# The gate's sigmoid in one ACT function instead of exp on ACT with add and reciprocal on DVE, in a fused attention and expert kernel

## The chip, the cores and the metric

The kernel runs on one core of a Trainium2 chip. The metric is the device time of one execution in microseconds (us), from runs without a profile. Beside them stands one profiled execution, which is where all rows come from. The engines are PE (matrix products, with PEld for loading the stationary operand), DVE (vector), ACT (activation functions, copies), POOL (a second, slower elementwise engine) and SP (here only a DMA queue). Each engine takes its instructions strictly in order and waits on semaphores where the program says so.

## The reference, cut to what matters

```python
x = attention(q, k, v)                                  # 2 x 768 tokens, 8 heads of 64: rows of 512
x_prev = x shifted down by one token
xk = mu_k * x + (1.0 - mu_k) * x_prev
xr = mu_r * x + (1.0 - mu_r) * x_prev
k = np.maximum(xk @ w_k, 0.0)                           # 512 -> 1024
v = k * k @ w_v                                         # 1024 -> 512
r = 1.0 / (1.0 + np.exp(-(xr @ w_r)))                   # the gate, 512 wide
x = r * v
h = np.maximum(x.T @ w_tok1, 0.0) @ w_tok2              # mixing over tokens, 768 -> 256 -> 768
u = x + h.T
out = u + np.maximum(u @ w_ch1, 0.0) @ w_ch2            # 512 -> 1536 -> 512
```

All numbers are float32. The kernel splits every operand of a product into a high and a low part and makes three products of each (`three`), so a product in the reference is three matrix instructions for each tile here.

## The kernel before, in words

There are three stages. The attention stage fills the first 125 us. The expert stage (xk, xr, k, v, r and the token mixing) follows until about 324 us, and the channel stage (w_ch1, w_ch2) takes the rest. The change lies in the expert stage.

The expert stage goes over four token tiles t of 384 tokens, each in three sub-tiles s of 128. In a tile PE makes the gate's product r(t, s) for each s (`r_product`), the product with w_k in eight chunks f of 128 hidden columns (`k_product`), and for each chunk its part of the product with w_v (`v_product`). The order is written out by hand: k0 k1 k2, then v0 k3, v1 k4, v2 k5, v3 k6, v4 k7, and v5, v6, v7 with no k between them. The products r of the next tile are woven into its first chunks, and the token mixing into tile 3 (`tok2_product`, `turn_u`).

Between a k chunk and its v chunk stand four steps on two engines, `k_chunk` on both: ACT takes the relu out of PSUM (L569, semaphore k_relu), DVE squares it (L801, k_sq), ACT copies the high part (L573, k_hi), DVE makes the low part (L803, k_lo). `v_product` waits for k_lo. In between, the same two engines make the mixed inputs of the next tile: ACT scales (L532), DVE adds (L788), ACT copies the high part (L540), and POOL makes the low part (L408; in tile 0 the first ones are made by DVE, L795). Everything on ACT and DVE is in one hand-written order, so a late step holds all behind it.

The gate before: ACT evaluates exp(-r) out of PSUM into the buffer `sig` (`exp_r`, L562, semaphore r_exped), DVE adds one (L809) and takes the reciprocal (L811, r_sig). `FIRST_SIGMOID` says behind which k chunks DVE does that in tile 0 (2, 5 and 7); in the later tiles it stands behind chunks 0, 1 and 2. The product `gate` on DVE (L818) reads `sig` at the tile's end. In tile 3, DVE also adds the token mixing's result (`u_sum`, L840), PE transposes it (`turn_u`, L1100) and DVE splits it (`ut_low`, L845).

POOL prepares weights by DMA and a subtraction (L341) and shares time on the SBUF side with DVE. ACT's function tables are loaded by an instruction of their own, ACT_TABLE_LOAD, placed by the build and not in the source; the kernel before has one, at its start, for exp (L450).

Of the kernel before, what the change touches and what calls it, by code (L numbers as in the profile page):

```python
# [22 lines left out]
ALU = mybir.AluOpType  # L23
ACT = mybir.ActivationFunctionType
# [3 lines left out]
def fused_block_kernel(nc, q, k, v, mu_k, mu_r, w_k, w_v, w_r, w_tok1, w_tok2, w_ch1, w_ch2, out):  # L28
# [16 lines left out]
    TILES = B * S // TT  # L45
    ST = TT // P
# [34 lines left out]
    with ctx:  # L81
        def sem(name):
            return ctx.enter_context(nc.semaphore(name))
# [41 lines left out]
        sig = work[:, 0:ST * DM].rearrange("p (s n) -> p s n", s=ST)  # L125
# [12 lines left out]
        def x_tile(b, half, s):  # L138
# [24 lines left out]
        mu_made, shifted = sem("mu_made"), sem("shifted")  # L163
        first_mixed = sem("first_mixed")
        mix_scaled, mix_made, mix_hi, mix_lo = sem("mix_scaled"), sem("mix_made"), sem("mix_hi"), sem("mix_lo")
        r_done, r_exped, r_plus1, r_sig = sem("r_done"), sem("r_exped"), sem("r_plus1"), sem("r_sig")
        k_done, k_relu, k_sq, k_hi, k_lo = sem("k_done"), sem("k_relu"), sem("k_sq"), sem("k_hi"), sem("k_lo")
        v_done, x_made, x_hi, x_lo = sem("v_done"), sem("x_made"), sem("x_hi"), sem("x_lo")
        tok1_done, tokh_hi, tokh_lo = sem("tok1_done"), sem("tokh_hi"), sem("tokh_lo")
        tok2_done, u_made, u_turned, ut_hi, ut_lo = (sem("tok2_done"), sem("u_made"), sem("u_turned"),  # L170
                                                     sem("ut_hi"), sem("ut_lo"))
# [46 lines left out]

        FIRST_TOK2, FIRST_TURN = (3, 5, 7), (4, 6)

        FIRST_SIGMOID = (2, 5, 7)

        def tok2_bank(t, s):

# [2 lines left out]
        def r_bank(t, s):  # L227

            return bank[2 + s if t == 0 else 5]
# [216 lines left out]
        def _(act):  # L446
# [95 lines left out]
            def finish_xk(t):  # L542

                for c in range(DC):
                    mix_high(t, 1, c)
                    if c + 2 < DC:
                        mix_chunk(t, 1, c + 2)
# [6 lines left out]
                act.activation(xhl[:, n % 2, 0, :].rearrange("p (c n) -> p c n", c=DC),  # L554
                               x_tile(t // 2, t % 2, s), ACT.Copy).then_inc(x_hi, 1)

            def exp_r(t, s):
                n = ST * t + s
                act.wait_ge(r_done, n + 1)
                if t > 0:  # L560
                    act.wait_ge(x_made, n - ST + 1)
                act.activation(sig[:, s, :], r_bank(t, s)[:, :], ACT.Exp, scale=-1.0).then_inc(r_exped, 1)  # L562

            def k_chunk(t, f):
                n = FC * t + f
# [26 lines left out]
            for t in range(TILES):  # L592
                if t > 0:
                    x_high_part(t - 1, 0)
                exp_r(t, 0)
                if t == 0:
                    exp_r(0, 1)
                    exp_r(0, 2)
                else:
                    x_high_part(t - 1, 1)  # L600
                k_chunk(t, 0)
                if t > 0:
                    exp_r(t, 1)
                    x_high_part(t - 1, 2)
                k_chunk(t, 1)
                if t > 0 and t % HALVES == 0:
                    token_hidden(t // HALVES - 1)
                if t > 0:
                    exp_r(t, 2)
                k_chunk(t, 2)  # L610
                more = t + 1 < TILES
                if more:
                    mix_chunk(t + 1, 0, 0)
                for f in range(3, FC):
                    c = f - 3
                    if more and c < DC:
                        mix_high(t + 1, 0, c)
                    elif more:
                        mix_chunk(t + 1, 1, 1)
                    k_chunk(t, f)  # L620
                    if more and c < DC:
                        mix_chunk(t + 1, (c + 1) // DC, (c + 1) % DC)
                    if t + 1 == TILES and f in FIRST_TURN:
                        ut_high(0, FIRST_TURN.index(f))
                if t + 1 < TILES:
                    finish_xk(t + 1)
# [6 lines left out]
            for t in range(TILES):  # L633
                for c in range(CC):
# [6 lines left out]
                    n = CC * t + c  # L641
# [10 lines left out]
        def _(dve):  # L652
# [150 lines left out]
                dve.tensor_tensor(hid[:, n % 3, 1, :], relu[:, n % 2, :], hid[:, n % 3, 0, :].bitcast(F32),  # L803
                                  ALU.subtract).then_inc(k_lo, 1)

            def sigmoid(t, s):
                n = ST * t + s
                dve.wait_ge(r_exped, n + 1)
                dve.tensor_scalar(sig[:, s, :], sig[:, s, :], 1.0, None, ALU.add).then_inc(r_plus1, 1)  # L809
                dve.wait_ge(r_plus1, n + 1)  # L810
                dve.reciprocal(sig[:, s, :], sig[:, s, :]).then_inc(r_sig, 1)  # L811

            def gate(t, s):
                n = ST * t + s
                dve.wait_ge(v_done, FC * (t + 1))
# [37 lines left out]
            for t in range(TILES):  # L853
                if t > 0:
                    gate(t - 1, 0)
                    gate(t - 1, 1)
                    x_low_part(t - 1, 0)
                    gate(t - 1, 2)
                    x_low_part(t - 1, 1)
                k_chunk(t, 0)  # L860
                if t > 0:
                    x_low_part(t - 1, 2)
                if t > 0:
                    sigmoid(t, 0)
                k_chunk(t, 1)
                if t > 0 and t % HALVES == 0:
                    token_hidden(t // HALVES - 1)
                if t > 0:
                    sigmoid(t, 1)
                k_chunk(t, 2)  # L870
                if t > 0:
                    sigmoid(t, 2)
                else:
                    sigmoid(0, FIRST_SIGMOID.index(2))
                more = t + 1 < TILES
                if more:
                    mixes(t + 1, 0, [0])
                for f in range(3, FC):
                    c = f - 3
                    if more and c >= DC:  # L880
                        mixes(t + 1, 1, [1])
                    k_chunk(t, f)
                    if more and c < DC:
                        mixes(t + 1, (c + 1) // DC, [(c + 1) % DC])
                    if t == 0 and f in FIRST_SIGMOID:
                        sigmoid(0, FIRST_SIGMOID.index(f))
                    if t + 1 == TILES and f in FIRST_TOK2:
                        u_sum(0, FIRST_TOK2.index(f))
                    if t + 1 == TILES and f in FIRST_TURN:
                        ut_low(0, FIRST_TURN.index(f))  # L890
                if t + 1 < TILES:
                    mixes(t + 1, 1, range(2, DC))
# [29 lines left out]
        def _(pe):  # L922
# [79 lines left out]
            def r_product(t, s):  # L1002
                n = ST * t + s
                if t > 0:
                    pe.wait_ge(r_exped, n)
                for c in range(DC):
                    if t == 0:
                        pe.wait_ge(first_mixed, 5 * c + 5)
                        if s == 0:
                            weights_ready(pe, "early", SLOT_WR + c)  # L1010
                    elif s == 0:
                        pe.wait_ge(mix_lo, (2 * t - 1) * DC + c + 1)
                    cols = slice(P * s, P * s + P)
                    x = [first_xr(c, h) if t == 0 else xkr[:, 0, h, c, :] for h in range(2)]
                    ins = three(r_bank(t, s)[:, :], [x[h][:, cols] for h in range(2)],
                                [W(SLOT_WR + c, h) for h in range(2)], c == 0, c == DC - 1)
                ins.then_inc(r_done, 1)
# [25 lines left out]
            def v_product(t, f):  # L1043
                n = FC * t + f
                if t == 0:
                    weights_ready(pe, "early", SLOT_WV + f)
                if f == 0 and t > 0:
                    pe.wait_ge(x_made, ST * t)
                elif f == 0:
                    pe.wait_ge(r_exped, ST)  # L1050
                pe.wait_ge(k_lo, n + 1)
                for s in range(ST):
                    ins = three(bank[2 + s][:, :], [hid[:, n % 3, h, P * s:P * s + P] for h in range(2)],
                                [W(SLOT_WV + f, h) for h in range(2)], f == 0, f == FC - 1)
                ins.then_inc(v_done, 1)
# [17 lines left out]
            def tok2_product(t, s):  # L1073
                n = ST * t + s
                sub = n % (ST * HALVES)
                if t < HALVES:
                    weights_ready(pe, "early", SLOT_TOK2 + sub // 2)

                if t == 0:
                    pe.wait_ge(ut_lo if s else r_exped, s if s else TILES * ST)  # L1080
                elif t == 1 and s == 0:
                    pe.wait_ge(tokh_lo, TF * B)
                elif s == 2:
                    pe.wait_ge(u_made, n - 1)
                else:
                    pe.wait_ge(u_made, ST * t)
                for f in range(TF):
                    col = 256 * f + P * (sub % 2)
                    ins = three(tok2_bank(t, s)[:, :],
                                [W(SLOT_TOK2 + sub // 2, h)[:, col:col + P] for h in range(2)],  # L1090
                                [tokh[:, t // HALVES, h, f, :] for h in range(2)], f == 0, f == TF - 1)
                ins.then_inc(tok2_done, 1)
# [108 lines left out]
```

## Time and profile before

| what | value |
|---|---|
| three runs | 552.96, 550.77, 553.04 us; median 552.96 |
| the profiled execution, first to last instruction | 550.0 us (no time of its own outside the span is given) |
| median less span | 2.96 us |
| PE busy | 498.7 us, 91% of the span |
| DVE busy | 287.3 us, 52% |
| ACT busy | 177.5 us, 32% |
| POOL busy | 155.5 us, 28% |

Busy time is the time in which an engine had an instruction in work. Consecutive matrix instructions overlap, so that one of 128x512 is shown as 0.40 us long while they follow each other every 0.23 us; distances between starts tell PE's rate, the lengths do not. A bracket behind a row gives the idle time of the engine before it and what ended it.

### The profile page before, as it was taken

The page shows a single profiled execution, that of the slowest core. Times are in us where ns is not written, and L with a number is a line of the kernel's source. Part 1 is how long each engine was busy: PE and PEld are TensorE (multiplying, and loading weights), DVE is VectorE, ACT ScalarE, POOL GpSimd, SP SyncE. Part 2 cuts the span into 40 slices and gives each one's busy share as a digit, 9 for nine tenths or more (in the row PEclk, how much of TensorE's full clock was granted, in tenths as well). Part 3 has the DMA queues.
Part 4 walks back from the last instruction along what each step waited for, and adds up shares of the span by engine and source line. Part 5 has one row for each costly group of instructions (what it writes and reads, how often), then busy time and mean ns, then how long its engine had stood idle before and what let it go on. Part 6 is the DMA issues. An engine that isn't in the chain of part 4 may idle for free.

```text
span 550.0 us, 7465 instructions
## 1 busy us (share of the span) xinstructions
PE 498.7 (91%) x2640; PEld 444.3 (81%) x2640; DVE 287.3 (52%) x577; ACT 177.5 (32%) x487; POOL 155.5 (28%) x167
## 2 busy tenths in 40 slices
PE   4478686759998999999998999999999999999996
PEld 4378686658896888889887888898988898889985
DVE  5577989884769786586678442222222212222112
ACT  4436464574444325524622221111111111111110
POOL 2213667673742612202317777100000000000000
PEclk9887979798998999999999999999999999999999
DMA  9987879041630410000008878100100020001001
GB/s 173 176 198 158 213 136 212 21 130 39 182 86 0 123 30 2 1 1 0 1 3 189 206 191 216 38 1 10 48 0 2 0 58 1 0 1 57 1 0 57
DMA packets 78077, 40.77 MB, mean 74 GB/s; under 512 B 51040, under 2 KB 72544, under 8 KB 77664
## 3 DMA queue, kind: packets, MB, share of 16 engines
q1 hardware_dynamic: 65632, 27.27, 22.0%
q0 software_dynamic: 11360, 13.11, 9.1%
q8 instruction: 18, 0.29, 0.2%
q10 hardware_dynamic: 1056, 0.00, 0.1%
q14 instruction: 11, 0.09, 0.1%
HBM read 36.05 MB, written 3.15 MB: 71 GB/s over the span
## 4 chain that ended last, share of the span: by engine, by line
PE 63%; DVE 24%; ACT 5%; issue 3%; DMA 2%; SPq 1%; DVEq 0%; ACTq 0%
PE bank L925 19%; PE bank L927 19%; PE bank L926 19%; DVE work L811 5%; DVE hid L803 3%; DVE Vsum L667 3%; DVE work L801 3%; PE bank L983 2%; ACT hid L573 2%; DVE Pr L701 1%; PE bank L938 1%; DVE work L788 1%; DVE KW L690 1%; DMA Knat<-in_k 1%; DVE rsum L707 1%
## 5 line engine op out<-in xcount | busy, mean ns | idle before, releaser
L925 PE MATMUL bank<-xkr,Wa 128*128 128x384 f32 x320 | 109.1, 341 | 1.2 <-DVE xkr L795 1.2
L927 PE MATMUL bank<-xkr,Wa 128*128 128x384 f32 x320 | 107.9, 337 | 0.0
L926 PE MATMUL bank<-xkr,Wa 128*128 128x384 f32 x320 | 107.9, 337 | 0.0
L925 PE MATMUL bank<-Wa,hid 128*128 128x512 f32 x240 | 96.2, 401 | 2.9 <-DVE hid L803 2.9
L927 PE MATMUL bank<-Wa,hid 128*128 128x512 f32 x240 | 95.5, 398 | 0.0
L926 PE MATMUL bank<-Wa,hid 128*128 128x512 f32 x240 | 95.1, 396 | 0.0
L912 DVE SCALAR_TENSOR_TENSOR hid<-bank,hid 128x384 fp32r<-128x384 f32 x48 | 26.8, 557 | 111.7 <-ACT hid L648 111.7
L648 ACT ACTIVATE hid<-bank 128x384 fp32r<-128x384 f32 x48 | 23.6, 492 | 163.3 <-PE bank L927 163.3
L925 PEld LDWEIGHTS bank<-xkr,Wa 128*128 128x128 f32 x320 | 60.1, 188 | 5.1 <-DVE xkr L795 2.1
L926 PEld LDWEIGHTS bank<-xkr,Wa 128*128 128x128 f32 x320 | 60.2, 188 | 2.7
L927 PEld LDWEIGHTS bank<-xkr,Wa 128*128 128x128 f32 x320 | 60.1, 188 | 0.0
L925 PEld LDWEIGHTS bank<-Wa,hid 128*128 128x128 f32 x240 | 45.4, 189 | 11.9 <-issue 3.1
L927 PEld LDWEIGHTS bank<-Wa,hid 128*128 128x128 f32 x240 | 45.5, 190 | 11.3
L926 PEld LDWEIGHTS bank<-Wa,hid 128*128 128x128 f32 x240 | 45.5, 189 | 8.3
L471 ACT ACTIVATE Pr<-Pr,negmax 128x120 f32<-128x120 f32 x96 | 36.7, 383 | 39.2 <-DVE negmax L701 39.2
L408 POOL TENSOR_TENSOR xkr<-work,xkr 128x384 fp32r<-128x384 f32 x24 | 24.6, 1031 | 80.9 <-ACT xkr L540 80.9
L341 POOL TENSOR_TENSOR Wa<-stage,Wa 128x512 fp32r<-128x512 f32 x31 | 40.1, 1293 | 23.4 <-DMA Wa<-in_moe_w_ch 17.9
L811 DVE RECIPROCAL work<-work 128x512 f32<-128x512 f32 x12 | 40.2, 3353 | 0.4
L347 POOL TENSOR_TENSOR Pr<-Pr,rinv 128x480 f32<-128x480 f32 x21 | 20.7, 987 | 58.2 <-DVE rinv L711 57.8
L938 PE MATMUL bank<-ident,Knat 128*128 128x128 f32 x48 | 10.3, 373 | 28.8 <-ACT QD L461 16.5
L803 DVE TENSOR_TENSOR hid<-work,hid 128x384 fp32r<-128x384 f32 x32 | 25.8, 805 | 18.9 <-ACT hid L573 18.9
L801 DVE TENSOR_TENSOR work<-work 128x384 f32<-128x384 f32 x32 | 24.3, 759 | 17.7 <-ACT work L569 17.7
(107 smaller groups left out, 759.5 us busy)
## 6 DMA issues: line engine op xcount, KB each, us to landing
Wa<-in_moe_w_ch POOLq DMA_DIRECT2D x24, 256.0 KB, 3.7
stage<-in_moe_w_ch SPq DMA_DIRECT2D x24, 256.0 KB, 2.9
VW<-in_v SPq DMA_DIRECT2D x16, 240.0 KB
Knat<-in_k SPq DMA_DIRECT2D x16, 192.0 KB, 4.7
Qnat<-in_q SPq DMA_DIRECT2D x16, 192.0 KB, 6.7
Vblk<-in_v SPq DMA_DIRECT2D x4, 768.0 KB, 5.9
out_x<-X SPq DMA_DIRECT2D x12, 256.0 KB, 2.9
Wraw<-in_moe_w_k POOLq DMA_DIRECT2D x2, 1024.0 KB, 7.1
```

Source lines behind the costliest of these rows:

```text
L341: pool.tensor_tensor(W(slot, 1), stage[:, n % 2, :], W(slot, 0).bitcast(F32), ALU.subtract).then_inc(w_ready, 1)
L347: pool.tensor_tensor(Pr[j][:, :, :], Pr[j][:, :, :], rinv[:, j, :].unsqueeze(2).broadcast_to([P, GU, KC]), ALU.mult).then_inc(normed, 1)
L408: pool.tensor_tensor(xkr[:, which, 1, c, :], mixt[:, m % 2, :], xkr[:, which, 0, c, :].bitcast(F32), ALU.subtract).then_inc(mix_lo, 1)
L471: act.activation(Pr[j][:, u, :], Pr[j][:, u, :], ACT.Exp, bias=negmax[:, j, u:u + 1], scale=-1.0, accum_out=rsum[:, j, u:u + 1]).then_inc( ...
L648: act.activation(hid[:, c % 3, 0, :], bank[c % 2][:, 0:TT], ACT.Relu).then_inc(c_hi, 1)
L801: dve.tensor_tensor(relu[:, n % 2, :], relu[:, n % 2, :], relu[:, n % 2, :], ALU.mult).then_inc(k_sq, 1)
L803: dve.tensor_tensor(hid[:, n % 3, 1, :], relu[:, n % 2, :], hid[:, n % 3, 0, :].bitcast(F32), ALU.subtract).then_inc(k_lo, 1)
L811: dve.reciprocal(sig[:, s, :], sig[:, s, :]).then_inc(r_sig, 1)
L912: dve.scalar_tensor_tensor(hid[:, c % 3, 1, :], bank[c % 2][:, 0:TT], 0.0, hid[:, c % 3, 0, :].bitcast(F32), ALU.max, ALU.subtract).then_i ...
L925: pe.matmul(dst, left[0], right[0], start=first, stop=False)
L926: pe.matmul(dst, left[0], right[1], start=False, stop=False)
L927: return pe.matmul(dst, left[1], right[0], start=False, stop=last)
```

## The change: what it does

ACT evaluates Sigmoid(r) straight out of PSUM into `sig`, and the add and the reciprocal on DVE are gone, twelve of each (four tiles by three sub-tiles). The semaphore r_sig is now raised by ACT, and what waited for r_exped (PE, for the PSUM bank) waits for r_sig. The order of all other instructions stays.

```diff
-            def exp_r(t, s):
+            def sigmoid_r(t, s):
                 n = ST * t + s
                 act.wait_ge(r_done, n + 1)
                 if t > 0:
                     act.wait_ge(x_made, n - ST + 1)
-                act.activation(sig[:, s, :], r_bank(t, s)[:, :], ACT.Exp, scale=-1.0).then_inc(r_exped, 1)
+                act.activation(sig[:, s, :], r_bank(t, s)[:, :], ACT.Sigmoid).then_inc(r_sig, 1)
...
-            def sigmoid(t, s):
-                n = ST * t + s
-                dve.wait_ge(r_exped, n + 1)
-                dve.tensor_scalar(sig[:, s, :], sig[:, s, :], 1.0, None, ALU.add).then_inc(r_plus1, 1)
-                dve.wait_ge(r_plus1, n + 1)
-                dve.reciprocal(sig[:, s, :], sig[:, s, :]).then_inc(r_sig, 1)
-
...
-                if t > 0:
-                    sigmoid(t, 0)
                 k_chunk(t, 1)
                 if t > 0 and t % HALVES == 0:
                     token_hidden(t // HALVES - 1)
-                if t > 0:
-                    sigmoid(t, 1)
                 k_chunk(t, 2)
-                if t > 0:
-                    sigmoid(t, 2)
-                else:
-                    sigmoid(0, FIRST_SIGMOID.index(2))
...
-                    if t == 0 and f in FIRST_SIGMOID:
-                        sigmoid(0, FIRST_SIGMOID.index(f))
...
             def r_product(t, s):
                 n = ST * t + s
                 if t > 0:
-                    pe.wait_ge(r_exped, n)
+                    pe.wait_ge(r_sig, n)
```

Three places show what the engines now get. Lines behind 218 are numbered one lower in the changed file, and from DVE's removed function on eight lower. First, ACT at the start of tile 0: the last copies of the mixed input, and then the gate of the three sub-tiles. Before:

```order
L532 ACTIVATE work<-X,mu 128x384 [waits mix_lo]
L540 ACTIVATE xkr<-work 128x384 [waits mix_made] x2
L562 ACTIVATE work<-bank2 128x512 [waits r_done,w_ready]
L562 ACTIVATE work<-bank3 128x512 [waits r_done]
L562 ACTIVATE work<-bank4 128x512 [waits r_done]
```

After the change:

```order
L531 ACTIVATE work<-X,mu 128x384 [waits mix_lo]
L539 ACTIVATE xkr<-work 128x384 [waits mix_made] x2
L561 ACT_TABLE_LOAD [waits r_done]
L561 ACTIVATE work<-bank2 128x512 [waits w_ready]
L561 ACTIVATE work<-bank3 128x512 [waits r_done]
L561 ACTIVATE work<-bank4 128x512 [waits r_done]
L568 ACTIVATE work<-bank0 128x384 [waits k_done]
```

A second table load now stands between the last copy and the first gate, and so ahead of the relu of chunk 0 (L568). It is the only one that is added; no load stands between the later Sigmoid, Relu and Copy instructions. Second, DVE in tile 0 at chunks 5, 6 and 7 (L801 and L803 are the square and the low part of a chunk, L788 the next tile's mixing). Before:

```order
L803 TENSOR_TENSOR hid<-work,hid 128x384 [waits k_hi]
L788 SCALAR_TENSOR_TENSOR work<-X,mu,work 128x384 [waits mix_scaled]
L809 TENSOR_SCALAR work<-work 128x512 [waits r_exped]
L811 RECIPROCAL work<-work 128x512 [waits r_plus1]
L801 TENSOR_TENSOR work<-work 128x384 [waits k_relu]
L803 TENSOR_TENSOR hid<-work,hid 128x384 [waits k_hi]
L788 SCALAR_TENSOR_TENSOR work<-X,mu,work 128x384 [waits mix_scaled] x2
```

After the change:

```order
L802 TENSOR_TENSOR hid<-work,hid 128x384 [waits k_hi]
L787 SCALAR_TENSOR_TENSOR work<-X,mu,work 128x384 [waits mix_scaled]
L800 TENSOR_TENSOR work<-work 128x384 [waits k_relu]
L802 TENSOR_TENSOR hid<-work,hid 128x384 [waits k_hi]
L787 SCALAR_TENSOR_TENSOR work<-X,mu,work 128x384 [waits mix_scaled] x2
```

The square of chunk 6 now follows the mixing directly. Third, DVE in tile 3, chunks 2 and 3 and the first sum of the token mixing. Before:

```order
L801 TENSOR_TENSOR work<-work 128x384 [waits k_relu]
L803 TENSOR_TENSOR hid<-work,hid 128x384 [waits k_hi]
L809 TENSOR_SCALAR work<-work 128x512 [waits r_exped]
L811 RECIPROCAL work<-work 128x512 [waits r_plus1]
L801 TENSOR_TENSOR work<-work 128x384 [waits k_relu]
L803 TENSOR_TENSOR hid<-work,hid 128x384 [waits k_hi]
L840 TENSOR_TENSOR X<-bank,X 128x4x128 [waits tok2_done]
```

After the change:

```order
L800 TENSOR_TENSOR work<-work 128x384 [waits k_relu]
L802 TENSOR_TENSOR hid<-work,hid 128x384 [waits k_hi]
L800 TENSOR_TENSOR work<-work 128x384 [waits k_relu]
L802 TENSOR_TENSOR hid<-work,hid 128x384 [waits k_hi]
L832 TENSOR_TENSOR X<-bank,X 128x4x128 [waits tok2_done]
```

The sum (now L832), for which the transposes on PE wait, has only the two chunks ahead of it.

## Rows read from the trace of the kernel before

**Rows 1.** The page: PE's busy line, and the lines of the chain that ended last.

```profile
PE 498.7 (91%) x2640; PEld 444.3 (81%) x2640; DVE 287.3 (52%) x577; ACT 177.5 (32%) x487; POOL 155.5 (28%) x167
PE bank L925 19%; PE bank L927 19%; PE bank L926 19%; DVE work L811 5%; DVE hid L803 3%; DVE Vsum L667 3%; DVE work L801 3%; PE bank L983 2%; ACT hid L573 2%; DVE Pr L701 1%; PE bank L938 1%; DVE work L788 1%; DVE KW L690 1%; DMA Knat<-in_k 1%; DVE rsum L707 1%
```

**Rows 2.** Waits of PE, 125 to 320 us: total us, times, longest us.

```profile
PE bank L925 <- DVE hid L803: 2.9, 2, 2.6
PE bank L1100 <- DVE X L840: 1.6, 1, 1.6
...
PE bank L925 <- DVE xkr L845: 0.4, 1, 0.4
```

**Rows 3.** Stretches: us, busy time and count of each engine, granted clock, DMA.

```profile
170.70:174.30 3.60, 3.53 (x9) 2.78 (x10) 3.01 (x5) 1.69 (x5) 1.00 (x1) 0.53 0.00 0
...
174.30:545.00 370.70, 368.50 (x1821) 325.62 (x1820) 153.35 (x196) 87.13 (x170) 71.48 (x73) 1.00 0.17 44
```

**Rows 4.** Timeline of PE around v6 of tile 0: start, length, instruction.

```profile
167.73 0.40 PE L927 MATMUL bank<-Wa,hid 128*128 128x512 f32 x1
170.77 0.65 PE L925 MATMUL bank<-Wa,hid 128*128 128x512 f32 x1 [2.65 <-DVE hid L803]
...
174.49 0.40 PE L925 MATMUL bank<-Wa,hid 128*128 128x512 f32 x1
174.73 0.40 PE L926 MATMUL bank<-Wa,hid 128*128 128x512 f32 x1
```

**Rows 5.** Timeline of DVE in tile 0, chunks 2 to 7.

```profile
149.68 3.35 DVE L811 RECIPROCAL work<-work 128x512 f32<-128x512 f32 x1
...
160.43 0.56 DVE L803 TENSOR_TENSOR hid<-work,hid 128x384 fp32r<-128x384 f32 x1 [0.59 <-ACT hid L573]
...
164.22 0.56 DVE L803 TENSOR_TENSOR hid<-work,hid 128x384 fp32r<-128x384 f32 x1 [0.59 <-ACT hid L573]
...
165.71 3.35 DVE L811 RECIPROCAL work<-work 128x512 f32<-128x512 f32 x1
...
170.07 0.56 DVE L803 TENSOR_TENSOR hid<-work,hid 128x384 fp32r<-128x384 f32 x1 [0.59 <-ACT hid L573]
...
172.78 0.56 DVE L803 TENSOR_TENSOR hid<-work,hid 128x384 fp32r<-128x384 f32 x1 [0.59 <-ACT hid L573]
```

**Rows 6.** Groups by line: count, busy us, mean ns of one, idle before.

```profile
L811 DVE RECIPROCAL work<-work 128x512 f32<-128x512 f32 x12 | 40.2, 3353 | 0.4
...
L809 DVE TENSOR_SCALAR work<-work 128x512 f32<-128x512 f32 x12 | 7.6, 637 | 0.0
...
L562 ACT ACTIVATE work<-bank 128x512 f32<-128x512 f32 x12 | 6.9, 592 | 6.2 <-PE bank L927 6.2
...
L450 ACT ACT_TABLE_LOAD x1 | 1.3, 1283 | 4.2 <-DVE KT L657 4.2
```

**Rows 7.** Timeline at the start of tile 0, all engines.

```profile
139.26 1.55 ACT L562 ACTIVATE work<-bank 128x512 f32<-128x512 f32 x3
140.83 0.49 ACT L569 ACTIVATE work<-bank 128x384 f32<-128x384 f32 x1
142.01 1.31 POOL L341 TENSOR_TENSOR Wa<-stage,Wa 128x512 fp32r<-128x512 f32 x1
142.50 1.24 DVE L803 TENSOR_TENSOR hid<-work,hid 128x384 fp32r<-128x384 f32 x1 [0.59 <-ACT hid L573]
144.79 0.40 PE L925 MATMUL bank<-Wa,hid 128*128 128x512 f32 x1
```

**Rows 8.** Timeline in tile 3 at the first sum and transpose, ACT and DVE.

```profile
292.86 0.49 ACT L569 ACTIVATE work<-bank 128x384 f32<-128x384 f32 x1 [2.54 <-PE bank L927]
294.00 3.35 DVE L811 RECIPROCAL work<-work 128x512 f32<-128x512 f32 x1
297.27 0.49 DVE L801 TENSOR_TENSOR work<-work 128x384 f32<-128x384 f32 x1
...
299.24 0.68 DVE L840 TENSOR_TENSOR X<-bank,X 128x512 f32<-128x512 f32 x1
```

More of the change, by code:

```diff
@@ L165, in fused_block_kernel @@
         mix_scaled, mix_made, mix_hi, mix_lo = sem("mix_scaled"), sem("mix_made"), sem("mix_hi"), sem("mix_lo")
-        r_done, r_exped, r_plus1, r_sig = sem("r_done"), sem("r_exped"), sem("r_plus1"), sem("r_sig")
+        r_done, r_sig = sem("r_done"), sem("r_sig")
         k_done, k_relu, k_sq, k_hi, k_lo = sem("k_done"), sem("k_relu"), sem("k_sq"), sem("k_hi"), sem("k_lo")
@@ L219, in fused_block_kernel @@
         FIRST_TOK2, FIRST_TURN = (3, 5, 7), (4, 6)
-        FIRST_SIGMOID = (2, 5, 7)
         def tok2_bank(t, s):
@@ L594, in _ @@
                     x_high_part(t - 1, 0)
-                exp_r(t, 0)
+                sigmoid_r(t, 0)
                 if t == 0:
-                    exp_r(0, 1)
-                    exp_r(0, 2)
+                    sigmoid_r(0, 1)
+                    sigmoid_r(0, 2)
                 else:
@@ L602, in _ @@
                 if t > 0:
-                    exp_r(t, 1)
+                    sigmoid_r(t, 1)
                     x_high_part(t - 1, 2)
@@ L608, in _ @@
                 if t > 0:
-                    exp_r(t, 2)
+                    sigmoid_r(t, 2)
                 k_chunk(t, 2)
@@ L1049, in v_product @@
                 elif f == 0:
-                    pe.wait_ge(r_exped, ST)
+                    pe.wait_ge(r_sig, ST)
                 pe.wait_ge(k_lo, n + 1)
@@ L1079, in tok2_product @@
                 if t == 0:
-                    pe.wait_ge(ut_lo if s else r_exped, s if s else TILES * ST)
+                    pe.wait_ge(ut_lo if s else r_sig, s if s else TILES * ST)
                 elif t == 1 and s == 0:
```

## The prediction

> **What bounds the kernel now.** I read the page first. PE is busy for 498.7 of 550.0 us, and the chain that ended last gives 5% of the span, some 27 us, to the reciprocal at L811 [rows 1]. That 27 us is not what the reciprocal costs: the chain goes through whatever was latest at each step, and PE may have had other work in the same time. So the second view is what PE itself waited for in the expert stage. There DVE's work held it for 2.9 us at two v chunks (2.6 us in one piece), 1.6 us at a transpose and 0.4 us at a token product [rows 2]. From 174.3 to 545 us PE is busy for all but 2.2 of 370.7 us, at full clock [rows 3], and those 2.2 us are the smaller of these waits: nothing else there can hide a saving, and what is saved in the expert stage arrives at the end. The other 46 of the 51.3 us in which PE is not busy are no part of these waits, and the change touches none of their instructions.
>
> Third, the place of the longest wait. The starts of PE's products in tile 0 stand 0.24 us apart (174.49 and 174.73); the one at 170.77 should have come at 167.96, 0.23 us after 167.73 [rows 4]. So 2.81 us are lost, of which the bracket tells 2.65; the missing 0.16 us is the restart, which I add to each wait. After this wait the clock is granted at 0.53 of full, the lower of its two levels (1.2 of 2.4 GHz) for nearly all of the stretch [rows 3]. Nine products take 3.72 us, 170.77 to 174.49 [rows 4], where nine at 0.233 us take 2.10. The dip costs 1.62 us more.
>
> **What goes away.** DVE loses twelve reciprocals of 3353 ns and twelve adds of 637 ns, 40.2 + 7.6 = 47.8 us of its work [rows 6]. What this is worth must be read where PE waits, place by place.
>
> *Tile 0, v6.* The low parts of chunks 4 and 5 start at 160.43 and 164.22, 3.79 us apart; that of chunk 6 at 170.07, 5.85 us later, with a reciprocal of 3.35 us ahead of it [rows 5]. Without this reciprocal alone chunk 6 would come at 164.22 + 3.79 = 168.01, end at 168.57, and reach PE 0.14 us later (170.07 + 0.56 to 170.77): 168.71, still 0.75 us behind 167.96. Chunk 7 follows 2.71 us after chunk 6 [rows 5], while PE needs it 2.10 us after; 0.6 us more. What pays these 1.35 us is the other reciprocal, at 149.68, ahead of chunk 3. With its add it gives chunks 3 to 7 some 3.35 + 0.6 = 3.95 us, less the 1.4 us by which ACT starts tile 0 later (below): 2.5 us against 1.35. I therefore count the whole wait as gone, and with it the dip of the clock: 2.81 + 1.62 = 4.43 us. Because DVE's two-input instructions stretch when POOL works beside them (next paragraph), I leave 0.2 us of a new wait there; its bounds are 0 and 1.35 us.
>
> *Tile 2, a v chunk.* The second wait at L803, 2.9 - 2.65 = 0.25 us [rows 2], lies behind the three reciprocals of that tile and goes: with its restart 0.4 us.
>
> *Tile 3, the transpose.* The sum at L840 starts at 299.24, behind the square at 297.27, which had to stand behind the reciprocal of 294.00. Its relu had been there since 292.86 + 0.49 = 293.35 [rows 8]. So all could come up to 3.9 us earlier, and 1.6 us is wanted: the wait goes, 1.6 + 0.16 = 1.75 us. Here too POOL can take back some; even two instructions stretched by 0.7 us (1.24 against 0.56 [rows 5, 7]) leave 2.5 us.
>
> *Tile 3, the token product.* The 0.4 us wait for L845 [rows 2] has no reciprocal near it. It depends on how DVE falls against POOL. It may stay or go: 0 to 0.55 us, and I take the middle, 0.3.
>
> Together 4.43 + 0.4 + 1.75 + 0.3 = 6.9 us.
>
> **What is added.** One table load on ACT, at the start of tile 0. The trace's only load takes 1283 ns [rows 6]. The three Exp start at 139.26, and the relu of chunk 0 follows at 140.83, without a gap [rows 7]. The load pushes it by 1.28 us, and by some 0.1 us of lost overlap: to 142.2. The low part of chunk 0 started 1.67 us after the relu, at 142.50, and took 1.24 us because POOL's subtraction ran from 142.01 to 143.32; it ended 0.42 us behind that one [rows 7]. Now it starts near 143.9 and ends between 144.4 (0.56 us, undisturbed) and 145.1 (1.24 us again). With the 0.14 us to PE, v0 starts between 144.6 and 145.25, where it stood at 144.79 [rows 7]. Cost 0 to 0.5 us; 0.3 taken, which is too short to lower the clock if the rows are a guide: the waits of 0.25, 0.4 and 1.6 us lie in a stretch that has full clock throughout [rows 2, 3]. If the cover, PE's products k1 and k2, were not there, all of 1.4 us would show.
>
> No row shows a Sigmoid. Its nearest row is Exp on the same tile from the same bank, 592 ns [rows 6]; the other bound is the reciprocal's 3353 ns, the one row in which an iterative function is evaluated on this tile. I take 592, since what changes is a function of the same engine with the same operands. In tiles 1 to 3 ACT has idle time ahead of its relus (2.54 us in the row shown [rows 8]), so that even some tenths more would not show.
>
> The Trainium skill speaks against the change here: "ScalarE: Activation LUTs", section "What ACT_TABLE_LOAD costs", says that a switch to another set of functions costs the load of about 1283 ns and about 1380 ns for draining, 2.66 us in total. By it the sum would be about 1.4 us smaller. The trace's 1283 ns agrees with the first part, and its only load lies at the start, where no row can show the second.
>
> **The sum.** 6.9 - 0.3 (v0) - 0.2 (v6, v7) = 6.4 us. The profiled span goes from 550.0 to 543.6; with the 2.96 us by which the median stands over the span, 552.96 becomes 546.5 us, 1.2% less. A measurement here tells some 0.5% (2.8 us) from no change.
>
> **The rivals.**
> *The load holds ACT for twice its own time* (it waits until ACT has run empty, and the gates wait behind it). As a bound from the row, another 1.3 us. The relu then comes at 143.5, k2 waits for the bank that it frees, and v0 behind that; PE loses the 1.3 us almost fully, since its cover is used up. Gain 6.4 - 1.3 = 5.1: 547.9 us. For it: ACT comes to the load straight from its last copies, where the trace's one load had an idle ACT ahead of it (4.2 us [rows 6]), so that this load may meet a full engine for the first time. Against it: the three Exp behind those copies start without a gap [rows 7]. No row decides; 30%. By the Trainium skill's figure for draining, in the section named above, this case would be the rule.
>
> *The wait at v6 shrinks but stays, or the clock dips all the same.* DVE's first chunks collide with POOL's subtractions, chunk 3 comes as late as before, and v6 and v7 wait 1.35 us; or the waits at v0, close behind those at the first k products, bring the clock down once, 1.6 us. Gain 6.4 - 1.15 - 1.6 = 3.65 if both, 5.25 or 4.8 if one: 547.7 to 549.3 us. With the slow load as well it is 2.4 us, within 0.5%. For it: DVE instructions stretched to twice their length beside POOL [rows 7]; against it: 2.5 us of room where 1.35 is needed, and full clock behind the shorter waits. 13%.
>
> *Slower: a Sigmoid costs ACT much more than an Exp.* Place: the three gates ahead of the relu of chunk 0. Each us more per gate delays it by three. At the reciprocal's 3353 ns that is 3 x 2.76 = 8.3 us on PE, with a dip of 1.6 us, against a gain of 6.4: 550.0 + 3.5 + 2.96 = 556.5 us. It decides from (6.4 - 1.6)/3 = 1.6 us more, a Sigmoid of 2.2 us. Nothing in the rows speaks for it. 3%.
>
> **How the numbers follow.** My forecast, one load at its own price and the waits gone, has 54%: 546.5 us. Its own range is 545.7 (no new wait at v0, v6, v7, and the token product's wait gone: 7.2 us) to 547.7 (v6 and v7 at 1.35). The slow load has 30% at 547.9, the dip or the late chunk 13% at 547.7 to 549.3, the slow Sigmoid 3%. For 8 in 10 the range reaches up to 549.0. Downwards it reaches to 543.8, because the runs before lie between 550.77 and 553.04 around one profile, and a median may fall 2.2 us lower. Faster by over 0.5%: the forecast, the slow load and most of the third case, 0.88. Within 0.5%: 0.09. Slower: 0.03.
>
> **What would show it.** In the changed profile: a second ACT_TABLE_LOAD of about 1283 ns at 139.4 us, the first Sigmoid straight behind it or 1.3 us later, and each about 592 ns; v0 of tile 0 at about 145; no wait of PE for the low part at v6, the nine products there in 2.1 us, and full granted clock in all of tile 0; no wait ahead of the transposes. PE's waits at these places, now 4.9 us [rows 2], should be under 1 us. I am wrong if the relu of chunk 0 is later than 143 us, if v6 still waits over 1 us, or if the clock falls once more in the expert stage.

## The result

The changed kernel takes 544.65 us (median of four runs, 543.93 to 545.79) where the kernel before takes 551.87 us (four runs on the same chips, 550.03 to 553.04): 7.2 us less, ratio 0.9874 with a 95% interval of 0.9841 to 0.9907. The profiled execution has a span of 542.0 us and took 543.93 us as a run; 8.0 us less span than before.

The page of the changed kernel, its busy line and the chain by engine, beside [rows 1]; the last line is the chain by engine in the kernel before:

```profile
PE 496.6 (92%) x2640; PEld 444.0 (82%) x2640; DVE 235.7 (43%) x553; ACT 180.1 (33%) x488; POOL 157.1 (29%) x167
...
PE 80%; DVE 11%; ACT 3%; issue 2%; DMA 2%; SPq 1%; DVEq 0%; ACTq 0%
```

```profile
PE 63%; DVE 24%; ACT 5%; issue 3%; DMA 2%; SPq 1%; DVEq 0%; ACTq 0%
```

DVE has lost 51.6 us of busy time and over half of its share of the chain, and the span has lost 8.0. The waits of PE from 125 to 320 us, which answer to [rows 2] (line numbers have moved: L802 makes the low part of a chunk, L794 the low part of the mixed input of tile 0):

```profile
PE bank L907 <- DVE xkr L794: 0.8, 1, 0.8
PE bank L907 <- DVE hid L802: 0.7, 1, 0.7
```

The wait of 2.65 us is gone, and so are those for the transposes and for the token product. What is new is 0.7 us at v0 of tile 0. The wait for the mixed input was there before, too, and longer:

```profile
PE bank L925 <- DVE xkr L795: 1.2, 2, 1.0
```

From v0 to the start of the channel stage PE is busy all the time, at full granted clock; columns as in [rows 3]:

```profile
144.07:315.65 171.58, 171.58 (x828) 150.06 (x829) 73.91 (x112) 68.23 (x132) 66.95 (x67) 1.00 0.25 65
```

The starts of PE's products cut the execution into pieces, and the pieces tell more than the run times, which scatter by 2 to 3 us. All in us; the last piece ends with the span.

| piece, by starts of PE's products | before | after | difference |
|---|---|---|---|
| span's start to k0 of tile 0 | 136.61 | 135.62 | -0.99 |
| k0 to v0 of tile 0 | 8.18 | 8.45 | +0.27 |
| v0 to the first r of tile 1 | 31.81 | 27.39 | -4.42 |
| tile 1 | 46.34 | 46.17 | -0.17 |
| tile 2 | 46.65 | 46.20 | -0.45 |
| tile 3, to the first channel product | 54.02 | 51.82 | -2.20 |
| channel stage to the end | 226.39 | 226.35 | -0.04 |

The expert stage (k0 to the first channel product) went from 187.00 to 180.03 us, 6.97 us less. The 0.99 us ahead of it belong to the attention stage, which both kernels have alike: over the ten traces of this study k0 starts between 135.5 and 138.6 us, whichever kernel it is, and the channel stage takes 226.3 to 226.5 us in each. So the expert stage is the measure for what follows. Not all of its gain is the change's: 0.66 us of it lie between k0 and the product of k0 at which PE last waits for the mixed input (2.71 us before, 2.05 after), ahead of anything that the change touches, and over the ten traces this piece goes from 1.65 to 2.77 us. Some 6.3 us are left for the change in this trace, and 5.7 by the same reckoning in its second one (below).

Two readings of the new place, at the start of tile 0. The timeline of ACT:

```profile
137.18 0.52 ACT L539 ACTIVATE xkr<-work 128x384 fp32r<-128x384 f32 x1 [0.27 <-DVE work L787]
137.72 1.28 ACT L561 ACT_TABLE_LOAD   x1
139.01 1.57 ACT L561 ACTIVATE work<-bank 128x512 f32<-128x512 f32 x3
140.46 0.51 ACT L568 ACTIVATE work<-bank 128x384 f32<-128x384 f32 x1
```

The load takes its 1.28 us, begins 0.02 us after the last copy ends, and the first Sigmoid begins 0.01 us after it. There is no time for draining to be seen. The three Sigmoids take 1.57 us together, where the three Exp took 1.55 [rows 7]. By groups, mean ns of one:

```profile
L561 ACT ACTIVATE work<-bank 128x512 f32<-128x512 f32 x12 | 7.0, 599 | 12.4 <-PE bank L909 12.4
```

599 ns for a Sigmoid, 592 for an Exp [rows 6]. The other reading is what follows on DVE, POOL and PE:

```profile
141.00 1.77 DVE L800 TENSOR_TENSOR work<-work 128x384 f32<-128x384 f32 x1 [2.71 <-ACT work L568]
141.04 1.30 POOL L340 TENSOR_TENSOR Wa<-stage,Wa 128x512 fp32r<-128x512 f32 x1
...
143.36 0.56 DVE L802 TENSOR_TENSOR hid<-work,hid 128x384 fp32r<-128x384 f32 x1 [0.59 <-ACT hid L572]
...
144.07 0.47 PE L907 MATMUL bank<-Wa,hid 128*128 128x512 f32 x1 [0.69 <-DVE hid L802]
```

The square of chunk 0 comes so late that it meets a subtraction on POOL, and it ends at 142.77, 0.43 us after POOL. The same happened before to the low part of this chunk, 0.42 us after POOL [rows 7]. The Trainium skill, "SBUF — State Buffer", section "Who interferes with whom", says that a DVE instruction with two SBUF inputs contends with an instruction of GpSimd (here POOL) that reads SBUF, and that the port pair which they share is an exclusive lock; the lengths in these rows agree. By the starts the square was 0.04 us ahead of POOL and ended behind it all the same, so the profile's starts do not tell for certain who comes first.

### The profile page after: what moved, and what is told of

It is laid out like the page before. It is cut to its first block, busy times and chain, and to the rows that moved or that the text cites. A ratio compares the mean times of both kernels' runs of the same rounds, so it can differ in the third digit from the quotient of the medians.

```text
span 542.0 us, 7442 instructions
## 1 busy us (share of the span) xinstructions
PE 496.6 (92%) x2640; PEld 444.0 (82%) x2640; DVE 235.7 (43%) x553; ACT 180.1 (33%) x488; POOL 157.1 (29%) x167
## 4 chain that ended last, share of the span: by engine, by line
PE 80%; DVE 11%; ACT 3%; issue 2%; DMA 2%; SPq 1%; DVEq 0%; ACTq 0%
PE bank L907 24%; PE bank L909 24%; PE bank L908 24%; DVE Vsum L666 3%; PE bank L965 2%; DMA Knat<-in_k 2%; PE bank L920 2%; DVE Pr L700 1%; DVE KW L689 1%; DVE rsum L706 1%; PE bank L946 1%; ACT Pr L470 1%; PE bank L955 1%; PE bank L1082 1%; DVE Kmax L684 1%
## 5 line engine op out<-in xcount | busy, mean ns | idle before, releaser
L340 POOL TENSOR_TENSOR Wa<-stage,Wa 128x512 fp32r<-128x512 f32 x31 | 41.2, 1329 | 22.3 <-DMA Wa<-in_moe_w_ch 17.1
L920 PEld LDWEIGHTS bank<-ident,Knat 128*128 128x128 f32 x48 | 7.6, 191 | 29.8 <-ACT QD L460 17.4
L946 PE MATMUL bank<-KW,QD 128*128 128x128 f32 x192 | 28.2, 295 | 1.5 <-DVE KW L692 1.5
```

Source lines behind the costliest of these rows:

```text
L340: pool.tensor_tensor(W(slot, 1), stage[:, n % 2, :], W(slot, 0).bitcast(F32), ALU.subtract).then_inc(w_ready, 1)
L920: ins = pe.transpose(b[:, P * m:P * m + P], Knat[z][:, 3 * i + m, :], ident[:, :])
L946: ins = pe.matmul(bank[2 + (z + j) % 2][:, P * u:P * u + P], QD[z][:, i, :], KW[z][:, i, :], start=True, stop=True)
```

## The experiments

Two theories stood against each other. A: only the places count where PE waited for DVE; the reciprocal is worth nothing elsewhere. B: each of the twelve reciprocals, with its add, gives its share. Beside them stood the question what the table load costs, and whether the wait at v6 had the cause that the prediction gave it. Ratios are to the kernel before on the same chip; that one took 552.39 us (19 runs) beside the first four kernels and 551.37 us (31 runs) beside the last four. The ratios with their intervals are those on record; for the last three kernels the quotient of the two medians lies 0.002, or 1.1 us, nearer to 1.

**The changed kernel again**, for comparison.

> The changed kernel once more, beside the others on one chip. Both theories: about 7 us less than the kernel before, as in its first runs (544.65 against 551.87 us). In its trace PE should again wait once in the expert stage for the low part of chunk 0 (0.69 us in the first trace, 0.86 us with the restart) and nowhere else from 140 us on.

Measured: 545.69 us, ratio 0.9878 (0.9854 to 0.9901). The expert stage takes 180.29 us. PE's waits, 125 to 320 us:

```profile
PE bank L907 <- DVE hid L802: 0.9, 1, 0.9
PE bank L907 <- DVE xkr L794: 0.5, 1, 0.5
PE bank L1082 <- DVE X L832: 0.3, 1, 0.3
```

The wait at v0 is there again, 0.9 us; a small one at a transpose in tile 3 has come, which the first trace did not have.

**The table load earlier.**

```diff
+            act.activation(warm[:, :], warm[:, :], ACT.Sigmoid)
             act.wait_ge(x_high, NG + 2)
             act.wait_ge(mu_made, 2)
```

> One Sigmoid on a scratch column stands ahead of the next wait on ACT, before the mixed input of tile 0 is begun, so that the table load falls into ACT's idle time there (1.59 us in the trace of the kernel before). Theory A (the load delays the relu of chunk 0 and so v0): the wait of 0.69 us goes, and the time is 0.86 us less than that of the changed kernel, near 543.8 us. Rival (the wait comes from POOL's subtraction stretching the square of chunk 0, 1.77 us long, and not from the load): the wait stays at 0.5 us or more and the time does not move.

Measured: 545.43 us, ratio 0.9874 (0.9847 to 0.9901): not to be told from the change by its time, so that the time alone would suit the rival; theory A's 543.8 us lie just below its interval (543.9 to 546.9). The trace decides. In it the load fills ACT's idle time ahead of tile 0, and PE has one wait left, for the mixed input. ACT's timeline, and the waits of PE:

```profile
131.62 1.28 ACT L584 ACT_TABLE_LOAD   x1
132.92 0.20 ACT L584 ACTIVATE warm<-warm 128x1 f32<-128x1 f32 x1
133.03 1.11 ACT L531 ACTIVATE work<-X,mu 128x384 f32<-128x384 f32 x2
```

```profile
PE bank L908 <- DVE xkr L795: 1.0, 1, 1.0
```

The wait at v0 is gone, though DVE's low part of chunk 0 was again stretched by POOL, to 1.27 us. So the load made the wait, and the collision alone does not. What it costs is read from the product at which PE last waits for the mixed input, in the kernel before, in the changed kernel's first trace and here:

```profile
139.32 0.44 PE L925 MATMUL bank<-xkr,Wa 128*128 128x384 f32 x1 [0.97 <-DVE xkr L795]
```

```profile
137.67 0.44 PE L907 MATMUL bank<-xkr,Wa 128*128 128x384 f32 x1 [0.84 <-DVE xkr L794]
```

```profile
139.03 0.44 PE L908 MATMUL bank<-xkr,Wa 128*128 128x384 f32 x1 [0.97 <-DVE xkr L795]
```

From there to v0 it takes 5.47 us before (144.79 - 139.32) and as much here (144.50 - 139.03), but 6.40 us in the changed kernel (144.07 - 137.67) and 6.62 in its second trace. So the load costs PE 0.93 and 1.15 us where it stands in the change, a little more than the 0.86 of theory A. The expert stage shows less of it, 179.48 us against 180.03 and 180.29, since PE waited longer for the mixed input here, and 0.45 us of the difference to the second trace lie in tile 3. In the time a gain of that size cannot be seen.

**Sigmoid in tile 0 alone, and in tiles 1 to 3 alone.** Both use the same edit, with `BY_ACT = (0,)` or `(1, 2, 3)`; `gate` then waits for ACT or DVE accordingly.

```diff
-                act.activation(sig[:, s, :], r_bank(t, s)[:, :], ACT.Exp, scale=-1.0).then_inc(r_exped, 1)
+                if t in BY_ACT:
+                    act.activation(sig[:, s, :], r_bank(t, s)[:, :], ACT.Sigmoid).then_inc(r_exped, 1)
+                else:
+                    act.activation(sig[:, s, :], r_bank(t, s)[:, :], ACT.Exp, scale=-1.0).then_inc(r_exped, 1)
...
             def sigmoid(t, s):
+                if t in BY_ACT:
+                    return
...
```

> Sigmoid on ACT in tile 0 alone; tiles 1 to 3 have exp on ACT with add and reciprocal on DVE as before (a third table load at the start of tile 1). Theory A (only the places count where PE waited): the wait of 2.65 us at v6 and the half clock behind it go, 4.43 us, less 0.86 us at v0: 3.6 us less than before; the waits in tiles 2 and 3 stay (0.2, 1.6 and 0.4 us). Rival B (each reciprocal with its add, taken from DVE, gives its share of the 7.2 us): 3/12 of it, 1.8 us less.

Measured: 546.79 us, ratio 0.9901 (0.9866 to 0.9936), that is 5.5 us less, 3.5 to 7.4; the 3.6 us of theory A lie at the lower end. The expert stage takes 182.89 us, 4.1 less than before. PE's waits (L1111 is the transpose, L856 the token product's input):

```profile
PE bank L1111 <- DVE X L851: 1.5, 1, 1.5
PE bank L936 <- DVE hid L808: 1.0, 2, 0.8
...
PE bank L936 <- DVE xkr L856: 0.4, 1, 0.4
```

The waits of tiles 2 and 3 stand as in [rows 2]; v6 of tile 0 waits no more, and v0 waits 0.8 us.

> The complement: tile 0 as before, Sigmoid on ACT in tiles 1 to 3. Theory A: the wait of 2.65 us at v6 of tile 0 and the half clock stay; those of tiles 2 and 3 go, 0.4 + 1.75 + 0.55 = 2.7 us less than before, and the table load, now at the start of tile 1, costs nothing since ACT has room there. Rival B: 9/12 of 7.2 us, 5.4 us less.

Measured: 551.01 us, ratio 0.9964 (0.9938 to 0.9990), 2.0 us less, 0.5 to 3.4. The expert stage takes 184.33 us, 2.67 less. PE's waits, and the stretch behind the longest of them:

```profile
PE bank L936 <- DVE hid L808: 3.3, 2, 2.6
...
PE bank L936 <- ACT work L574: 0.2, 1, 0.2
```

```profile
172.60:177.40 4.80, 4.74 (x14) 3.72 (x15) 4.18 (x6) 2.59 (x6) 1.30 (x1) 0.64 0.00 0
```

The wait of 2.6 us at v6 and the fall of the clock behind it are there; all of tile 3's waits are gone. Three tiles of four were changed here, for 2.0 us (2.7 in the expert stage); the one tile of the run above gave 5.5 (4.1). Theory B wanted 5.4 here and 1.8 in the run above; both intervals leave it out. No wait of PE follows the table load that each of the two kernels adds at the start of tile 1. The gains of the expert stage nearly add up (4.1 + 2.7 = 6.8, against 7.0), but a single trace is good to about 1 us only: tile 0, whose instructions are those of the kernel before, takes 33.04 us from v0 to the first r of tile 1 here, against 31.81, with 0.7 us of a wait at v3 that the trace before does not have.

**Sigmoid in tile 1 alone**, `BY_ACT = (1,)`.

> Sigmoid on ACT in tile 1 alone, where PE waited for nothing; the other tiles as before (table loads at the start of tile 1 and of tile 2). Theory A: no change, 0.0 us, and the same waits of PE as before. Rival B (each reciprocal gives its share): 3/12 of 7.2 us, 1.8 us less.

Measured: 551.18 us, ratio 0.9996 (0.9972 to 1.0021): no change, and 1.8 us is outside the interval. Tile 1 takes 46.17 us, against 46.34. And yet the expert stage of this trace is 1.6 us shorter than before. Tile 3, whose instructions are those of the kernel before, is 2.1 us shorter (51.94 against 54.02), while tile 0 took 0.6 us longer from k0. PE has no wait for the transposes in tile 3, and none for the token product, so that the waits were not the same as before, as the expectation had them. The timeline of DVE and POOL tells why the transposes did not wait; L808 is the low part of chunk 2, L817 the add:

```profile
289.79 0.56 DVE L808 TENSOR_TENSOR hid<-work,hid 128x384 fp32r<-128x384 f32 x1 [0.59 <-ACT hid L578]
289.92 1.58 POOL L343 TENSOR_TENSOR Wa<-stage,Wa 128x512 fp32r<-128x512 f32 x1 [2.12 <-DMA Wa<-in_moe_w_ch]
290.26 1.52 DVE L817 TENSOR_SCALAR work<-work 128x512 f32<-128x512 f32 x1
```

And at the same place in the kernel before:

```profile
290.33 1.28 POOL L341 TENSOR_TENSOR Wa<-stage,Wa 128x512 fp32r<-128x512 f32 x1 [1.98 <-DMA Wa<-in_moe_w_ch]
290.35 1.67 DVE L803 TENSOR_TENSOR hid<-work,hid 128x384 fp32r<-128x384 f32 x1 [0.59 <-ACT hid L573]
...
291.94 2.02 DVE L809 TENSOR_SCALAR work<-work 128x512 f32<-128x512 f32 x1
```

Before, POOL came 0.02 us ahead of DVE, and both DVE instructions ran into subtractions: 3.69 us. Here DVE came 0.13 us ahead: 2.08 us. POOL's start hangs on a DMA. The 1.6 us are just what the transpose waited. In the three other traces with reciprocals in tile 3 the same two instructions took 3.5 to 3.7 us together, and the transpose waited 1.5 to 1.6 us. So that wait needed both, the reciprocals and an unlucky meeting with POOL; four of the five traces with reciprocals in tile 3 have it, this one has not. The time of this kernel, with no change by its median, agrees with that: the profiled execution was the fastest of ten (549.30 to 553.78 us), and the missing wait was its luck.

**One reciprocal of tile 0 left out**, with its add: the one next to the wait (`s == 1`, shown here) or the one three chunks ahead (the same edit with `s == 0`).

```diff
             def sigmoid(t, s):
+                if t == 0 and s == 1:
+                    return
                 n = ST * t + s
                 dve.wait_ge(r_exped, n + 1)
+                n -= t > 0 or s > 1
...
```

> The kernel before with the add and the reciprocal of one sub-tile left out: the second of tile 0, which stands right ahead of chunk 6's square. Its gate is exp(-r) and not the sigmoid. By the working of the prediction chunk 6 still comes late, at 164.22 + 3.79: PE waits some 0.6 to 0.75 us at v6 and again up to 0.6 us at v7, the clock does not fall, and the gain is 4.43 - 1.4 = 3.0 us. Rival (this reciprocal alone made the wait): no wait at v6, gain 4.4 us.

Measured: 549.00 us, ratio 0.9937 (0.9918 to 0.9957), 3.5 us less, 2.4 to 4.5, which by itself leaves out neither the 3.0 us of the prediction's working nor the rival's 4.4; the medians lie 2.4 us apart, and the expert stage is 2.3 us shorter. The waits decide. PE's timeline at v6 and at v7, and DVE's at the square of chunk 6:

```profile
169.27 0.47 PE L928 MATMUL bank<-Wa,hid 128*128 128x512 f32 x1 [0.56 <-DVE hid L803]
...
171.99 0.48 PE L928 MATMUL bank<-Wa,hid 128*128 128x512 f32 x1 [0.37 <-DVE hid L803]
```

```profile
166.88 1.10 DVE L801 TENSOR_TENSOR work<-work 128x384 f32<-128x384 f32 x1 [0.97 <-ACT work L569]
```

The two short waits came as worked out, and no fall of the clock follows them: v0 to the first r of tile 1 takes 29.29 us, against 31.81. With the reciprocal gone DVE now waits 0.97 us for the relu of chunk 6.

> The kernel before with the add and the reciprocal of the first sub-tile of tile 0 left out, which stand three chunks ahead of the wait, between chunks 2 and 3; the one next to the wait stays. Its gate is exp(-r) and not the sigmoid. By the working of the prediction all chunks from 3 on come 3.9 us earlier on DVE, PE finds the low part of chunk 6 ready, and the gain is the whole 4.4 us. Rival (only the reciprocal next to the wait counts): the wait stays at 2.65 us, with the half clock, gain 0.

Measured: 549.93 us, ratio 0.9955 (0.9921 to 0.9989), 2.5 us less, 0.6 to 4.4 (the medians lie 1.4 us apart); the expert stage is 3.0 us shorter. Neither the expectation nor its rival was right: PE waits 0.58 us at v6 and 0.38 us at v7. DVE's timeline, the low parts of chunks 3, 4, 5 and 6 and the reciprocal that stayed, and behind it one row each of POOL and ACT:

```profile
153.43 1.55 DVE L803 TENSOR_TENSOR hid<-work,hid 128x384 fp32r<-128x384 f32 x1 [0.59 <-ACT hid L573]
...
158.16 0.70 DVE L803 TENSOR_TENSOR hid<-work,hid 128x384 fp32r<-128x384 f32 x1 [0.59 <-ACT hid L573]
...
162.82 0.56 DVE L803 TENSOR_TENSOR hid<-work,hid 128x384 fp32r<-128x384 f32 x1 [0.59 <-ACT hid L573]
...
164.32 3.35 DVE L814 RECIPROCAL work<-work 128x512 f32<-128x512 f32 x1
...
168.67 0.56 DVE L803 TENSOR_TENSOR hid<-work,hid 128x384 fp32r<-128x384 f32 x1 [0.59 <-ACT hid L573]
```

```profile
153.28 1.28 POOL L341 TENSOR_TENSOR Wa<-stage,Wa 128x512 fp32r<-128x512 f32 x1 [0.16 <-DMA Wa<-in_moe_w_tok]
```

```profile
158.48 0.62 ACT L532 ACTIVATE work<-X,mu 128x384 f32<-128x384 f32 x1 [0.35 <-POOL xkr L408]
```

The chunks follow each other by 4.73 and 4.66 us, not by 3.79 as in [rows 5]: the low part of chunk 3 is stretched to 1.55 us, and behind it ACT waits 0.35 us for POOL to free the mixing buffer. An earlier chain runs into POOL's weight subtractions, which had been over by the time of the later one: before, the last of them ended at 155.53 and the low part of chunk 3 started at 156.54. Chunk 5 comes 5.81 us before v6 is due (168.40 + 0.23 - 162.82), where it came 3.74 us before it (167.96 - 164.22): of 3.95 us that were taken out three chunks ahead, 2.07 arrive, and 2.65 - 2.07 is the wait that is left.

**Three table loads in the place of one.**

```diff
...
             def sigmoid_r(t, s):
                 n = ST * t + s
+                if n == 0:
+                    act.activation(warm[:, 1:2], warm[:, 1:2], ACT.Sigmoid)
+                    act.activation(warm[:, 2:3], warm[:, 2:3], ACT.Exp)
```

> The changed kernel with two more switches of the table at the same place (a Sigmoid and an Exp on scratch columns ahead of the first gate). A load at its own price of 1.28 us and a scratch activation of 0.2 us: 3.0 us more on ACT, of which PE has no cover left: 2.7 to 3 us more at k2 and v0 than in the changed kernel, and 1.6 us more if the clock falls behind so long a wait: 547.5 to 549.2 us. Rival (each switch also waits until ACT has run empty, 1.4 us more each): 5.5 us and the dip, 551 us or more.

Measured: 550.85 us, ratio 0.9970 (0.9948 to 0.9993), 1.7 us less than before, 0.4 to 2.9. The expert stage takes 184.70 us, 4.4 more than in the second trace of the changed kernel. ACT's timeline:

```profile
140.66 1.28 ACT L559 ACT_TABLE_LOAD   x1
141.96 0.20 ACT L559 ACTIVATE warm<-warm 128x1 f32<-128x1 f32 x1
142.17 1.28 ACT L560 ACT_TABLE_LOAD   x1
143.46 0.20 ACT L560 ACTIVATE warm<-warm 128x1 f32<-128x1 f32 x1
143.67 1.28 ACT L564 ACT_TABLE_LOAD   x1
```

PE's timeline at k2, and the stretch behind it:

```profile
146.97 0.69 PE L910 MATMUL bank<-xkr,Wa 128*128 128x384 f32 x1 [2.81 <-ACT work L571]
```

```profile
147.00:153.30 6.30, 6.30 (x18) 5.82 (x19) 5.07 (x5) 1.92 (x4) 5.52 (x6) 0.51 0.68 185
```

Loads and scratch activations follow each other with 0.01 to 0.02 us between them. The two more switches cost ACT 3.0 us. From k0 to the first r of tile 1 PE takes 40.69 us, 5.0 more than in the second trace of the changed kernel (35.65): the wait of 2.81 us, and 3.1 us that the lower clock takes (6.30 us at 0.51, so 6.30 x 0.49), less the wait of 0.9 us at v0, which has gone into them. Tile 3 takes 0.6 us less, since nothing waits at a transpose. On ACT this is what loads at their own price want; 1.4 us more for each switch would have shown as gaps there, and there are none. The median lies above the expectation's range of 547.5 to 549.2 us and close to the rival's 551, so that the time alone would speak for the rival. What the expectation had too small was the fall of the clock: it set 1.6 us for it, and it cost 3.1 here. With that the upper end would be 550.7 us.

## Why the prediction was right

544.65 us was measured, 546.5 predicted, and the range of 543.8 to 549.0 holds it. Against the median before that stood at the time (552.96) the change seems 8.3 us; against runs of before on the same chips it is 7.2 (5.1 to 8.8 by the interval), predicted 6.4. The trace gives the change 6.3 us: 4.42 in tile 0 from v0 on, 0.17 in tile 1, 0.45 in tile 2 and 2.20 in tile 3, less 0.93 for the load. Two terms on the way were wrong, the worth of the first reciprocal and the cost of the load; in the sum they did little. Point by point, by the pieces of the table above:

- **v6 of tile 0 with the dip of the clock**, predicted 4.43 us: the piece is 4.42 us shorter. Tile 0 alone and its complement show that this is the largest part. That the clock's fall hung on the long wait is shown from both sides: it comes behind the waits of 2.6 to 2.8 us (before, tiles 1 to 3 alone, tile 1 alone, three loads), and not behind the shorter ones of tile 0 (0.6 us at most at v6 and v7 with one reciprocal left out).
- **What pays for v7 as well**: here a step was wrong. "With its add it gives chunks 3 to 7 some 3.95 us" counts the first reciprocal in full; with it alone left out 2.07 us arrived. The step before it, that the neighbour alone would leave a short wait at v6 and another at v7 (0.75 and 0.6 us), was borne out as 0.56 and 0.37. In the changed kernel both reciprocals are gone and the error does no harm, as the timeline of DVE (chunks 5 and 6) and the start of v6 show:

```profile
160.74 0.56 DVE L802 TENSOR_TENSOR hid<-work,hid 128x384 fp32r<-128x384 f32 x1 [0.59 <-ACT hid L572]
...
164.53 0.56 DVE L802 TENSOR_TENSOR hid<-work,hid 128x384 fp32r<-128x384 f32 x1 [0.59 <-ACT hid L572]
...
167.26 0.40 PE L907 MATMUL bank<-Wa,hid 128*128 128x512 f32 x1
```

  Chunk 6 is ready at 165.09, 2.2 us ahead of v6. The low part of chunk 5 starts 16.67 us behind v0 (160.74 - 144.07), where it was 19.43 (164.22 - 144.79): 2.8 us are gained ahead of v6's own reciprocal, against 3.95 - 1.4 = 2.5 in the text. That this came out so near is luck: less than 3.95 us arrives, and the 1.4 us for the load do not go off, as v0 itself comes later with the load. The 0.2 us set aside for a new wait were not needed.
- **Tile 2**, predicted 0.4 us: 0.45.
- **Tile 3**, predicted 1.75 + 0.3 us: 2.20. The wait for the token product went, too. The text took the reciprocal for the cause of the transpose's wait; tile 1 alone shows that the meeting with POOL was needed for it as well.
- **The load**, predicted 0.3 us at v0, bounds 0 and 0.5: 0.69 and 0.91 us of wait, and v0 later by 0.93 and 1.15 us, above the bounds, and shown to be the load by moving it. The text had POOL stretch the low part of chunk 0; it was the square, earlier in the chain and by 1.2 us. In the table only +0.27 us is left of it, since the piece ahead of it, with the wait for the mixed input (0.8 against 1.2 us), was 0.66 us shorter than before. That is luck of this trace.
- **The rivals**: ACT held for twice the load's time is excluded by the timeline (0.02 and 0.01 us around the load) and by the ACT rows of three loads in a row. With it goes, for this case, the figure of about 1380 ns for draining at every switch, which the Trainium skill, "ScalarE: Activation LUTs", section "What ACT_TABLE_LOAD costs", gives; the measurement decides. A slow Sigmoid is excluded: 599 ns. The late chunk did not come in the changed kernel.
- The attention stage gave another 1 us in the profiles, which is no part of the change.

## What to carry to other kernels

A chain that ended last had put 27 us on the reciprocal and DVE lost 52 us of work, but the gain was 7: read what the bound engine waited for, place by place, add the clock behind a long wait, and count nothing else. Work that is taken out of a chain arrives at a wait only in part: of the 3.95 us of a reciprocal with its add, 2.1 us arrived at v6, whether it was the one next to the wait (without it DVE waits for the relu) or the one three chunks ahead (behind which the chain ran into POOL). A table load is worth a look for idle time on ACT ahead of it, where a scratch activation can place it; here that takes away a wait of 0.7 to 0.9 us, which the run times are too rough to show. Where two traces are compared, look first at what differs ahead of the change: here 0.66 us of the expert stage and nearly 1 us of the attention stage did.

## What the runs showed of the hardware

An instruction of DVE with two inputs in SBUF that met a subtraction of POOL ended 0.41 to 0.43 us after POOL in the rows above; where DVE came 0.13 us ahead, in tile 1 alone, it took its usual 0.56 us, and POOL's subtraction took 1.58 us against 1.28. In tile 3 such a meeting was worth 1.6 us. The wait of PE with which the clock came down was 2.6 to 2.8 us long each time, and none of the waits of 0.2 to 1.6 us in the expert stage did it. What the fall cost differed: 1.6 us at v6, in all three traces that have it, and in the trace with three loads some 3.1 us, worked out from its stretch of 6.30 us at 0.51 of the clock.
